# Attention, routed experts and a dense block: 28 expert slots and one group of left-over jobs instead of 26 and two

## The diff under test

The slots become 28 and the groups one, so there are eight visits, at slots 4, 7, 8, 11, 12, 15, 16 and 19. Every visit's raw weights come in two halves with a semaphore each, and each half is asked for once the visit before has used it. The left-over tables are cut in three parts that stand before, between and in the steps of the first slot, and GpSimd waits for them at two places; other tables move between the first slots. ScalarE asks for the next set's eight units in three portions (4, 2, 2), one slot apart. Of w_in's eight remainders GpSimd makes six early and one late, and VectorE makes one in the last slot.

```diff
--- before.py
+++ after.py
@@ -51,19 +51,19 @@
     NC = DM // P
     NP = B * H // 2
     PPB = H // 2
-    SLOTS = 26
+    SLOTS = 28
     FULL = 2 * N // P
     GIVEN = 2
-    GROUPS = 2
+    GROUPS = 1
     QUARTER = P // 4
     JOBS = 4 * GROUPS
     assert leftover_jobs(2 * N, E, SLOTS, GIVEN, QUARTER) <= JOBS
     assert E - 1 <= SLOTS - 1 and 2 * N <= P * SLOTS
     VISITS = 8 * GROUPS
-    VISIT_AT = [4, 5, 6, 7, 9, 10, 11, 12, 14, 15, 16, 17, 19, 20, 21, 22]
+    VISIT_AT = [4, 7, 8, 11, 12, 15, 16, 19]
     VISIT_IN = {t: v for v, t in enumerate(VISIT_AT)}
-    LEFT_GATHER_AT = {VISIT_AT[8 * g] if g else 3: g for g in range(GROUPS)}
-    assert len(VISIT_AT) == VISITS and VISIT_AT[0] >= 4 and VISIT_AT[-1] <= SLOTS - 4
+    LEFT_GATHER_AT = {VISIT_AT[8 * g - 2] + 2 if g else 3: g for g in range(GROUPS)}
+    assert len(VISIT_AT) == VISITS and VISIT_AT[0] >= 4 and VISIT_AT[-1] <= SLOTS - 3
     SCALE = 1.0 / float(D) ** 0.5
     NS = int(n_sink)
     GL = 2 * E
@@ -217,7 +217,8 @@
     GT = GRP // P
     W_OUT_ROUND_AT = {at: UNITS // 2 + n for n, at in enumerate((5, 7, 10, 13))}
     W_OUT_AT = {at: UNITS // 2 + n for n, at in enumerate((7, 10, 13, 15))}
-    INPUT_EARLY = 5
+    INPUT_EARLY, INPUT_LATE = UNITS - 2, UNITS - 1
+    LOADS_BY_SLOT = ((0, UNITS // 2), (UNITS // 2, UNITS - 2), (UNITS - 2, UNITS))
     COMBINE_AT = {3 * s + 3: s for s in range(GT)}
     TURN_AT = {at: s for s, at in enumerate((6, 8, 11, 14))}
     x2T = [mish.tensor("x2T0", [P, 2, NC, GRP], f32r)]
@@ -278,13 +279,13 @@
         g, k = v // 8, v % 8
         return g, k // 4, k % 4 // 2, k % 2
 
-    def raw_part(v, ex):
+    def raw_part(v, n, ex):
 
         g, half, lower, pair = visit_kind(v)
-        rows = slice((4 * half if lower else 0) * P + 2 * pair * P, (4 * half if lower else 0) * P + 2 * (pair + 1) * P)
+        c = (4 * half if lower else 0) + 2 * pair + n
         if lower:
-            return w2[ds(ex, 1), rows, :].rearrange("a (c p) n -> p (a c) n", p=P)
-        return w1[ds(ex, 1), rows, half * 512:(half + 1) * 512].rearrange("a (c p) n -> p (a c) n", p=P)
+            return w2[ds(ex, 1), c * P:(c + 1) * P, :].rearrange("a p n -> (a p) n")
+        return w1[ds(ex, 1), c * P:(c + 1) * P, half * 512:(half + 1) * 512].rearrange("a p n -> (a p) n")
 
     MM3 = ((0, 0), (0, 1), (1, 0))
 
@@ -312,7 +313,7 @@
         unit_loaded = [sem(f"unit_loaded{u}") for u in range(UNITS)]
         tokens_gathered = [sem(f"tokens_gathered{i}") for i in range(XG)]
         y_stored = sem("y_stored")
-        left_loaded = sem("left_loaded")
+        left_loaded = [sem(f"left_loaded{n}") for n in range(2)]
         left_gathered = sem("left_gathered")
         left_stored = sem("left_stored")
         pair_gathered = [sem(f"pair_gathered{i}") for i in range(GT)]
@@ -351,6 +352,7 @@
         ramps_ready = sem("ramps_ready")
         tables_ready = sem("tables_ready")
         sets_ready = sem("sets_ready")
+        left_shift_ready = sem("left_shift_ready")
         left_hots_ready = sem("left_hots_ready")
         left_summed = sem("left_summed")
         left_rows_ready = sem("left_rows_ready")
@@ -455,7 +457,10 @@
         TOTALS, EARLY = bank[6][:, 0:E], bank[6][:, E:2 * E]
         FIRST_IDX, INDEX = bank[4][:, 0:2], bank[5][:, 0:SLOTS]
         LEFT_ROWS, LEFT_FOLD = bank[7][:, 0:JOBS], bank[7][:, JOBS:JOBS + GROUPS]
-        USED_ALL = 4 * VISITS
+
+        def used_by(v, n=1):
+
+            return 8 * v + 4 * (n + 1)
 
         def head_at(u, hd):
 
@@ -579,10 +584,13 @@
             def load_raw(v):
 
                 g = v // 8
-                for n in range(4):
-                    if v % 8 == 0:
-                        of_job[n] = sp.value_load(left_expert[0:1, 4 * g + n:4 * g + n + 1], min_val=0, max_val=E - 1)
-                    sp.dma_start(raw[:, n], raw_part(v, of_job[n])).then_inc(left_loaded, 16)
+                for n in range(2):
+                    if v > 0:
+                        sp.wait_ge(left_used, used_by(v - 1, n))
+                    for q in range(4):
+                        if v % 8 == 0 and n == 0:
+                            of_job[q] = sp.value_load(left_expert[0:1, 4 * g + q:4 * g + q + 1], min_val=0, max_val=E - 1)
+                        sp.dma_start(raw[:, q, n], raw_part(v, n, of_job[q])).then_inc(left_loaded[n], 16)
 
             for t in range(SLOTS):
                 if t - 1 in VISIT_IN and VISIT_IN[t - 1] % 8 == 7:
@@ -597,7 +605,6 @@
                     sp.wait_ge(left_routed, 1)
                     load_raw(0)
                 if t in VISIT_IN and VISIT_IN[t] + 1 < VISITS:
-                    sp.wait_ge(left_used, 4 * (VISIT_IN[t] + 1))
                     load_raw(VISIT_IN[t] + 1)
             for g in range(N // GRP):
                 for s in range(GT):
@@ -719,8 +726,8 @@
                     pool.wait_ge(qk_ready, 4 * NP)
                     nc.gpsimd.tensor_copy(ramps[:], ramp[:].unsqueeze(2).broadcast_to([P, P, QT])).then_inc(ramps_ready, 1)
 
-            def remainders(s, parity):
-                for u in range(UNITS):
+            def remainders(s, parity, first=0, last=UNITS):
+                for u in range(first, last):
 
                     pool.wait_ge(rounded, UNITS * (s - 1) + (u + 1))
                     nc.gpsimd.tensor_tensor(cols(parity, 1, u * UNIT, UNIT), stage[:, u, :],
@@ -755,6 +762,7 @@
             for t in range(1, XG - 1):
                 gather(t)
             first_set(UNITS - 1, 1)
+            pool.wait_ge(left_shift_ready, 1)
             first_set(UNITS - 1, 2)
 
             for t in range(SLOTS):
@@ -766,8 +774,10 @@
                 if t in LEFT_GATHER_AT:
                     gather_left(LEFT_GATHER_AT[t])
                 if t == 0:
-                    remainders(1, 1)
-                    pool.wait_ge(tables_ready, 1)
+                    pool.wait_ge(left_hots_ready, 1)
+                    remainders(1, 1, 0, 1)
+                    pool.wait_ge(sets_ready, 1)
+                    remainders(1, 1, 1, UNITS)
                     continue
                 now = pool.value_load(set_cut[0:1, t:t + 1], min_val=0, max_val=E - 2)
                 was = pool.value_load(set_cut[0:1, t - 1:t], min_val=0, max_val=E - 2)
@@ -804,7 +814,7 @@
             pool.sem_inc(gathers_begun, 1)
             for j in range(GT):
                 gather_pair(j)
-            input_remainders(INPUT_EARLY, UNITS)
+            input_remainders(INPUT_LATE, UNITS)
             for j in range(GT):
                 add_first(j)
             for u in range(UNITS // 2):
@@ -951,14 +961,22 @@
                 end = act.value_load(set_end[0:1, prev:prev + 1] if isinstance(prev, int) else set_end[0:1, ds(prev, 1)],
                                      min_val=1, max_val=SLOTS)
                 act.wait_ge(slot_done, end)
+                return end
+
+            def load_by_slots(s, following, end, slots=2):
+
+                for n, (first, last) in enumerate(LOADS_BY_SLOT):
+                    if n > 0:
+                        act.wait_ge(slot_done, end + min(n, slots))
+                    load_set(s, following, first, last)
 
             with act.Fori(2, E - 1) as s:
-                freed(s)
+                end = freed(s)
                 round_set(s, s % 2, 0, UNITS)
-                load_set(s, expert_of_set(s + 1), 0, UNITS)
-            freed(E - 1)
+                load_by_slots(s, expert_of_set(s + 1), end)
+            end = freed(E - 1)
             round_set(E - 1, (E - 1) % 2, 0, UNITS)
-            load_set(E - 1, E, 0, UNITS)
+            load_by_slots(E - 1, E, end, 1)
             freed(E)
             round_set(E, E % 2, 0, UNITS)
             load_set(E, E + 1, 0, INPUT_EARLY)
@@ -967,7 +985,6 @@
                 act.wait_ge(pair_gathered[j], 32)
                 for to, col in ((ya, j), (yb, NT + j)):
                     nc.scalar.activation(to[j][:], to[j][:], ACT.Copy, scale=gate_w[:, col:col + 1]).then_inc(first_scaled, 1)
-            load_set(E, E + 1, INPUT_EARLY, UNITS)
 
             def round_w_out(u):
                 act.wait_ge(unit_loaded[u], 16 * SETS)
@@ -976,6 +993,8 @@
             act.wait_ge(up_done, 2 * SLOTS)
             for u in range(UNITS // 2):
                 round_w_out(u)
+            act.wait_ge(split, UNITS * (E + 1))
+            load_set(E, E + 1, INPUT_EARLY, UNITS)
             act.wait_ge(slot_done, SLOTS)
 
 
@@ -1377,7 +1396,7 @@
             V.tensor_copy(set_of[:, 0:SLOTS], pl["set_f"][:, 0:SLOTS])
             V.tensor_scalar(set_cut[:, 0:SLOTS], pl["set_f"][:, 0:SLOTS], float(E - 2), None, ALU.min).then_inc(tables_ready, 1)
 
-            def left_tables():
+            def left_offsets():
 
                 V.tensor_tensor(pl["given"][:], upto, before, ALU.subtract)
                 after(V.tensor_scalar(pl["part"][:], p_u[:], 5, None, ALU.logical_shift_right))
@@ -1386,9 +1405,16 @@
```

(55 more changed lines are left out.)

## The computation

```python
def _moe_ref(x, w_gate, w_noise, noise, w1, w2):        # x: 1536 x 512, 8 experts, F = 1024
    logits = x @ w_gate
    noisy_logits = logits + np.log1p(np.exp(x @ w_noise)) * noise
    top2 = np.argpartition(-noisy_logits, 2, axis=1)[:, :2]
    ...                                                  # softmax over the two: top2_w
    for e in range(E):
        for k in range(2):
            mask = top2[:, k] == e
            h = np.maximum(x[mask] @ w1[e], 0.0)
            out[mask] += top2_w[mask, k, None] * (h @ w2[e])
    return out

def _moe2_ref(x, w_in, w_out):                           # 512 -> 2048 -> 512
    h = x @ w_in
    sp = np.where(h > 20.0, h, np.log1p(np.exp(np.minimum(h, 20.0))))
    return ((h * np.tanh(sp)) @ w_out).astype(np.float32)

def reference(**kwargs):
    attn_out = _attn_ref(...)    # 2 x 8 heads x 768 x 64: 4 sinks and a causal window of 128
    x = attn_out rearranged to 1536 x 512
    return _moe2_ref(_moe_ref(x, ...), ...)
```

## Baseline

| | |
|---|---|
| time of the profiled execution | 773.49 us |
| its span | 771.7 us |
| TensorE matmuls | 742.2 us busy (96%) |
| VectorE, ScalarE, GpSimd | 505.7, 288.1, 299.2 us busy |
| TensorE idle at left-over matmuls until raw weights landed | 17.1 us, 6 times |
| 16 left-over visits | 256 matmuls of 32 columns, median 593 ns |
| granted TensorE clock, 340 to 360 us | 0.83 |
| granted TensorE clock, 127 to 160 us | 0.90 |
| GpSimd | one unbroken run of remainders from 116.94 us, 11.74 us long |
| DMA share, 200 to 220 us; 260 to 280 us | 0.96; 0.97 |

### One profiled run, no edit

How to read it: one execution, slowest core, us unless ns; L and a number is a source line. 1 busy time by engine, 2 the same in 40 slices (tenths; PEclk the granted TensorE clock), 3 DMA queues, 4 the chain that set the end, 5 groups by cost and what they waited for, 6 DMA issues and landing times.

```text
span 771.7 us, 13086 instructions
## 1 busy us (share of the span) xinstructions
PE 742.2 (96%) x4256; PEld 589.2 (76%) x4256; DVE 505.7 (66%) x924; ACT 288.1 (37%) x629; POOL 299.2 (39%) x299
## 2 busy tenths in 40 slices
PE   9999996999989989989999899989999999999997
PEld 6888875887758767866686678868888888888886
DVE  6889878645534443533353345489998988887876
ACT  7898630030300300300303031436554555454443
POOL 5898726483740650460927336941210020000000
PEclk9999998999999999998999999999999999999999
DMA  5895511777673595593867746411110110010001
GB/s 175 276 318 177 152 42 54 273 254 278 242 277 137 194 325 179 176 324 113 304 216 258 263 163 194 147 55 28 28 44 11 56 54 1 1 55 1 1 0 56
DMA packets 64115, 113.86 MB, mean 148 GB/s; under 512 B 19248, under 2 KB 21168, under 8 KB 64048
## 3 DMA queue, kind: packets, MB, share of 16 engines
q1 hardware_dynamic: 46256, 65.39, 25.1%
q10 hardware_dynamic: 13600, 33.96, 12.2%
q0 software_dynamic: 4192, 13.64, 5.5%
HBM read 98.82 MB, written 14.16 MB: 146 GB/s over the span
## 4 chain that ended last, share of the span: by engine, by line
PE 83%; DMA 7%; DVE 4%; POOL 3%; ACT 1%; issue 1%; SPq 1%; ACTq 0%; DVEq 0%; POOLq 0%
PE bank L1928 16%; PE bank L1847 14%; PE bank L1865 14%; PE bank L1950 12%; DMA raw<-in_moe_w 7%; PE bank L1955 6%; PE bank L1831 5%; PE bank L1666 4%; PE bank L1633 3%; PE bank L1770 2%; PE bank L1647 2%; PE bank L1678 2%; PE bank L1763 1%; DVE plan_given L1382 1%; POOL wgt L782 1%
## 5 line engine op out<-in xcount | busy, mean ns | idle before, releaser
L726 POOL TENSOR_TENSOR wgt<-stage,wgt 128x1024 f32 (+1 forms) x56 | 132.2, 2399 | 108.4 <-ACT wgt L927 108.4
L927 ACT ACTIVATE wgt<-stage 128x1024 f32 (+1 forms) x64 | 61.7, 1046 | 293.0 <-PE bank L1865 273.1
L1847 PE MATMUL bank<-wgt,xT 128*128 (+1 forms) x612 | 156.0, 404 | 0.0
L1865 PE MATMUL bank<-wgt,hT 128*128 (+1 forms) x624 | 155.8, 399 | 0.0
L1847 PEld LDWEIGHTS bank<-wgt,xT 128*128 128x128 f32 x612 | 113.8, 192 | 38.4 <-issue 15.8
L1928 PE MATMUL bank<-x2T,wgt 128*128 128x512 f32 (+1 forms) x588 | 138.2, 385 | 0.0
L1865 PEld LDWEIGHTS bank<-wgt,hT 128*128 128x128 f32 x624 | 113.5, 188 | 21.6
L1928 PEld LDWEIGHTS bank<-x2T,wgt 128*128 128x128 f32 x588 | 108.7, 188 | 21.9
L1950 PE MATMUL bank<-wgt,gT 128*128 128x512 f32 x384 | 98.5, 396 | 3.8 <-ACT gT L1004 3.8
L1477 DVE TENSOR_SCALAR h<-bank 128x512 f32<-128x512 f32 x52 | 35.9, 691 | 82.0 <-PE bank L1847 80.6
L1950 PEld LDWEIGHTS bank<-wgt,gT 128*128 128x128 f32 x384 | 72.1, 190 | 19.0 <-issue 4.2
(11 more groups left out here) (258 smaller groups left out, 1074.6 us busy)
## 6 DMA issues: line engine op xcount, KB each, us to landing
raw<-in_moe_w SPq DMA_DIRECT2D x64, 512.0 KB, 6.2
stage<-in_moe_w ACTq DMA_DIRECT2D x48, 512.0 KB, 5.9
stage<-in_moe_w SPq DMA_DIRECT2D x16, 512.0 KB, 5.2
y_dram<-y_sb SPq DMA_DIRECT2D x26, 256.0 KB, 2.2
stage<-in_moe_w_in ACTq DMA_DIRECT2D x8, 512.0 KB, 7.8
stage<-in_moe_w_out ACTq DMA_DIRECT2D x8, 512.0 KB, 3.7
v_in<-in_v SPq DMA_DIRECT2D x8, 384.0 KB
out<-o_sb SPq DMA_DIRECT2D x11, 256.0 KB, 2.4
```

Source lines behind the costliest of these rows:

```text
L726: nc.gpsimd.tensor_tensor(cols(parity, 1, u * UNIT, UNIT), stage[:, u, :], cols(parity, 0, u * UNIT, UNIT).bitcast(fp32), ALU.subtract).th ...
L927: nc.scalar.activation(cols(parity, 0, u * UNIT, UNIT), stage[:, u, :], ACT.Copy).then_inc(rounded, 1)
L1847: ins = T.matmul(HA[half][:], xT[:, a, c, :], cols(par, b, c * F + half * 512, 512), start=c == 0 and n == 0, stop=c == NC - 1 and n == 2)
L1865: ins = T.matmul(bank[5][:], hT[:, a, c, :], cols(par, b, NC * UNIT + c * DM, DM), start=c == 0 and n == 0, stop=c == F // P - 1 and n == 2)
```

## On the chip

The kernel now needs 2.4% less time.

| | before | after |
|---|---|---|
| median | 771.89 us (770.9 to 773.42, 4 runs) | 753.23 us (751.96 to 754.95, 4 runs) |
| ratio | | 0.9758, 95% interval 0.9732 to 0.9784 |
| span of the profiled execution | 771.7 us | 751.7 us |
| TensorE matmuls busy | 742.2 us (96%) | 739.0 us (98%) |
| bytes moved | 113.86 MB | 98.12 MB |

A forecast was written before the change was run, and what follows sets the result against it. TensorE was taken to bound the expert stage. From 771.8 us, add 24.6 for slots, subtract 17 for visits, 15 for raw-weight waits and 5.5 for the left-over table: 758.9, called 759 us, range 752 to 767.

The forecast's parts named there:

- The added work: Expert-stage slots on TensorE: two more slots cost 24.6 us, eight fewer visits give back 17 us, so 7.6 us slower.
- The forecast's worst case: Raw loads still collide with set loads and the first slot stalls on VectorE: 778 us; chance of slower 0.06.
- The waits for raw weights: TensorE at four visits whose raw weights had not landed: about 19 us lost with slower clock, 15 us gained.
- the share that would stay: Raw-weight waits expected to remain at three pairs of visits in neighbouring slots: 4 us.
- 4 MB in some 13 us: Load queues at neighbouring visits: this traffic still nearly fills them, so 4 us of waiting was left in.
- The left-over table: First slot: TensorE's 6.0 us wait, from a 7.96 us VectorE instruction, should go if GpSimd is held; gain 5.5 us.
- The hand-over: From the slots to the last stage: keeps its distance, GpSimd having one unit fewer ahead of the sums; no time given.

## Afterwards

### Why the prediction was right, and where its terms were off

The forecast was 759 us, with 752 to 767 as the range; 753.23 us was measured, so time and direction held, near the range's lower end. The main cause of the gain is that TensorE no longer waits for the left-over jobs' raw weights: in the stretch of the slots 17.9 us of 324.5 were such waits with the slower clock behind them, and none of the 312.9 us after were. Asking for each set of weights in portions, put alone into the kernel before, already ended 11.7 us of it. Against this stand 6.3 us of added work. The rest of the 20.0 us by which the span fell is 5.3 us ahead of slot 4, the left-over table's, and 3.1 us in the dense block.

**The added work was right.** The forecast took two more slots at 12.3 us each, less eight visits at 2.1 us each, to be 7.6 us slower. The slots kept their pace of 12.29 us. A group's turns of x and h, 1.3 us, also go with the eight visits and had been left out, so it is 6.3 us. (The forecast's worst case, in which only the work counts, is 771.8 + 24.6 - 17 = 779.4 us by its own terms and not 778.)

**The waits for raw weights were found, and the share that would stay was mis-sized.** The forecast put the loss at about 19 us and left 4 us of it, since three pairs of visits remain in neighbouring slots. It was 17.9 us, and nothing stayed. In the changed kernel ScalarE begins to round a set, and so to free its staging buffer for the next, at 191, 245 and 298 us, while the second raw load of a pair is asked for at about 218, 272 and 325 us: by then even an unbroken load of a set is nearly over. Undoing the portions alone showed it (752.6 us, no wait): there the last unit of the first of these sets was asked for by 212.9 us, 4.8 us ahead of the raw load at 217.7 us. With the visits side by side but the portions kept, it was 751.99 us; with both undone 758.7 us. The step that failed is the sentence that 4 MB in some 13 us would still nearly fill the queues in each close pair: the two loads no longer fall together, and where they do, as in the kernel with the visits side by side, half a set lets the raw weights land in time.

How the collision looks in the kernel before. First ScalarE's timeline when the set is freed, then the queue that asks for raw weights, then TensorE's timeline at the visit of slot 7:

```profile
196.93 4.86 ACT L927 ACTIVATE wgt<-stage 128x1024 f32 x5 [31.73 <-PE bank L1865]
...
205.60 11.99 ACTq L933 DMA_DIRECT2D stage<-in_moe_w  x6
...
213.65 2.04 SPq L585 DMA_DIRECT2D raw<-in_moe_w  x4
...
228.45 3.59 PE L1831 MATMUL bank<-raw,left_hT 128*32 128x512 f32 x16 [2.52 <-DMA raw<-in_moe_w]
```

The set's last units are still being asked for up to 217.6 us when the visit's 2 MB follow at 213.65 us. From 213.5 to 228.5 us the DMA engines are busy to 0.93 and move 327 GB/s, 4.9 MB in all; the raw weights land 14.8 us after they were asked for, and a slot has only some 12.5 us of work to hide that. The visit then takes 3.59 us instead of 1.92.

**What the parts of the change bring, one by one.** The portions alone, put into the kernel before, took the waits above pace from 17.9 to 6.2 us, and the time from 770.54 to 762.42 us. With portions, halves and moved tables but 26 slots and 16 visits as before, the waits were 5.5 us and the time 749.43 us (747.99 to 751.84). So the exchange of a group of visits for two slots ends the last 5.5 us of waits and pays 6.3 us of work for it: by the profiles a nearly even trade, by the times even or up to some 4 us worse, which stays open. The gain is in how the loads are asked for and in the tables, not in the exchange. What asking by halves adds to the portions was not tried by itself. With 16 visits, TensorE's own waits for raw weights were 5.9 us without the halves and 3.1 us with them, and the first group's two short ones (0.53 and 0.61 us) were gone; but one of the waits that stayed was followed by the slower clock, so that the losses, 6.2 and 5.5 us, differ by less.

**The left-over table was right in cause and size.** The forecast gave it 5.5 us, from VectorE's 8-column instruction of 7.96 us that ended just as GpSimd paused. Slot 4 begins 5.3 us earlier, of which 0.3 us was already there at 108 us, ahead of the tables. That the earlier place does not do it without GpSimd's pauses was shown by taking only these waits out of the changed kernel: 764.42 us, and a table multiplication of 192 columns took 12.04 us. Whether the pauses would do it at the old place was not tried. The same multiplication, and a table's subtraction that had to wait for a short remainder, in VectorE's timeline of the changed kernel:

```profile
112.44 1.84 DVE L1406 TENSOR_TENSOR plan_offset<-plan_left_end,plan_left 128x8 f32<-128x8 f32 x1
...
115.13 0.35 DVE L1411 TENSOR_TENSOR rt_sel<-rt_oh,plan_offset 128x192 f32<-128x192 f32 x1
```

GpSimd's remainder there ran from 112.96 to 114.25 us, and the subtraction ended at 114.28 us: a little of the old wait is left, and it is most of the 0.9 us that TensorE waits for h.

The Trainium skill, page "SBUF — State Buffer", section "Who interferes with whom", says that a VectorE instruction with two inputs in SBUF contends with a GpSimd instruction that reads SBUF, that one with at most one SBUF input outside the 2-port modes does not, and that the one that comes second blocks. The traces agree: the 192-column multiplication reads two SBUF tiles and took 12.04 us beside the remainders, while the subtraction of a remainder of hT, one input in a PSUM bank, kept its 0.69 us in every slot. Who came first the records do not show: VectorE's 12.04 us begin 0.25 us ahead of GpSimd's run, and it was VectorE that was held.

**The hand-over was called unchanged, and it gained 3.1 us.** The forecast said that it keeps its distance and gave it no term. TensorE indeed goes from the last slot to the first turn without a gap in both, and GpSimd's first gather of a token's rows begins 20.3 us ahead of that turn before and 18.2 us after. But behind it VectorE's first `expv` instruction of the dense block waits for GpSimd's remainders of w_out. VectorE's timeline in the kernel before, the first two of these instructions:

```profile
499.89 5.41 DVE L1572 TENSOR_SCALAR expv<-expv 128x512 f32<-128x512 f32 x1 [1.89 <-ACT expv L1011]
...
510.26 0.43 DVE L1572 TENSOR_SCALAR expv<-expv 128x512 f32<-128x512 f32 x1
```

and GpSimd's there, before the change:

```profile
483.50 7.09 POOL L782 TENSOR_TENSOR wgt<-stage,wgt 128x1024 fp32r<-128x1024 f32 x3
...
495.56 9.45 POOL L812 TENSOR_TENSOR wgt<-stage,wgt 128x1024 fp32r<-128x1024 f32 x4
```

and after it, GpSimd's and then VectorE's:

```profile
469.12 2.41 POOL L792 TENSOR_TENSOR wgt<-stage,wgt 128x1024 fp32r<-128x1024 f32 x1
...
476.49 9.45 POOL L822 TENSOR_TENSOR wgt<-stage,wgt 128x1024 fp32r<-128x1024 f32 x4
```

```profile
482.87 3.35 DVE L1609 TENSOR_SCALAR expv<-expv 128x512 f32<-128x512 f32 x1 [1.90 <-ACT expv L1030]
```

TensorE's first products that need the result, before and after the change:

```profile
511.21 3.28 PE L1950 MATMUL bank<-wgt,gT 128*128 128x512 f32 x8 [3.81 <-ACT gT L1004]
...
492.14 2.06 PE L1986 MATMUL bank<-wgt,gT 128*128 128x512 f32 x8 [1.76 <-ACT gT L1023]
```

The run of four begins 1.5 us behind the end of the slots before (495.56 against 494.06) and 0.7 us ahead of it after (476.49 against 477.17), since the late remainders of w_in are one and no longer three, where the forecast counted one fewer and gave it no time; VectorE's instruction then takes 3.35 us instead of 5.41. TensorE's wait for gT falls from 3.8 to 1.8 us, and the slow clock that followed the longer one does not come: before, the eight matmuls behind it took 3.28 us at a granted clock of 0.61 (511 to 514.5 us), and after they took 2.06 us at 1.00. That the w_in part alone does this was read from the traces and not tried by itself, but all kernels agree: with three late remainders `expv` took 5.37 and 5.41 us, and with one it took 3.35 us or less. With the visits side by side the same run ended at 484.34 us, further ahead still, and `expv` took 1.13 us; with the portions undone it took 1.14 us.

Sum by the profile: -17.9 waits, +6.3 work, -5.3 table and start, -3.1 hand-over make -20.0 us, and the span fell by 20.0 us. The measured time is 5.8 us under the forecast. The waits kept by mistake (4.0), the hand-over (3.1) and the turns (1.3) make 8.4 us; the other way go the waits put 1.1 us too high, the table 0.2 us too high, and the medians, which fell by 1.3 us less than the spans. So part of the errors cancelled, and that part was luck.

### What to carry to other kernels

Before work is traded against waits, look at when the loads are asked for: here a buffer refilled once per step was late only where its 2 MB met the load of a set, and with one group of visits, sending the set in portions or moving visits to other slots each removed the collision. With two groups the portions removed two thirds of the loss, with no change of the work. Where two parts of a change guard against the same collision, undoing them one at a time shows nothing; undo both as well. A tiny VectorE instruction with a time of several us, beside a run of GpSimd, marks a port that is held: put it where GpSimd stands still, and make GpSimd stand still there, since the earlier place alone can put the hold in front of the busiest engine.

### What the hardware showed that was not expected

In the three long cases of these traces GpSimd's hold lasted for a run of instructions, not for one. In the kernel without GpSimd's waits, VectorE's 192-column multiplication came to hand at 116.55 us, GpSimd's five remainders of about 2.3 us each ran without a gap from 116.80 to 128.37 us, and the multiplication ended at 128.59 us; it got in at none of the four borders between them. The 7.96 us instruction in the kernel before ended at 128.71 us, GpSimd's run there at 128.68 us, and `expv` at 505.30 us behind a run that ended at 505.01 us.

A short wait of TensorE can cost more than its own length, and the length alone does not tell when. These are single waits for raw weights, each with the time at which it ended and the granted clock in the 4 us behind it:

| kernel, end of the wait | wait | granted clock behind it |
|---|---|---|
| changed kernel with both parts undone, 224.20 us | 2.36 us | 0.63 |
| kernel with 16 visits and all else kept, 422.76 us | 1.84 us | 0.57 |
| kernel before, 228.45 us | 2.52 us | 0.57 |
| kernel before, 288.28 us | 2.16 us | 1.00 |
| kernel before with portions alone, 429.91 us | 3.15 us | 1.00 |

Behind the first the next 18 matmuls took 1.6 us longer. The longest of the five left no mark, and the shortest did. What decides between them stays open.
